# Linear attention before two expert layers: four buffers for loaded heads, and the queries' projection kept in one piece

### Which function is being tuned?

```python
def phi(x):
    proj = einsum('bhsd,df->bhsf', x, w_phi)
    proj = proj - max(abs(proj), axis=-1)
    return concatenate([exp(proj), exp(-proj)], axis=-1)
q_p, k_p = phi(q), phi(k)
kv = einsum('bhsf,bhsd->bhfd', k_p, v)
z = sum(k_p, axis=2)
num = einsum('bhsf,bhfd->bhsd', q_p, kv)
den = einsum('bhsf,bhf->bhs', q_p, z) + 1e-06
x = num / den            # then moe(x), then moe2 of that
```

### What was edited?

The buffer for queries and keys holds four pairs, one for each place in a batch, with a semaphore each; the values keep two. A load of a pair's queries and keys is issued once the pair four before it is projected, after the values' load of two pairs ahead. The queries' projection is issued whole, in front of the sums' transposes; before, it was cut into three parts (18, 16 and 2 matmuls), in front of the transposes, between these and the gate products, and behind the gate products. GpSimd's wait for the second layer's preset rows moves behind the first layer's fill.

```diff
-        qk = sba("qk", [P, 2, 2, S])
+        qk = sba("qk", [P, HP, 2, S])
...
-        s_qk = [[sem(f"s_{n}{i}") for i in range(2)] for n in ("q", "k")]
+        s_qk = [[sem(f"s_{n}{i}") for i in range(HP)] for n in ("q", "k")]
...
-            def load_pairs(first, last):
-                with sp.Fori(first, last) as two:
-                    for par in range(2):
-
-                        sp.wait_ge(s_proj[0], two * 2 + (par - 1))
-                        sp.wait_ge(s_proj[1], two * 2 + (par - 1))
-                        load_qk(two * 2 + par, par)
-                        sp.wait_ge(s_kv, two * 2 + (par - 1))
-                        load_v(two * 2 + par, par)
+            def load_four(first, last):
+
+                with sp.Fori(first, last) as four:
+                    for c in range(HP):
+                        sp.wait_ge(s_kv, four * HP + (c + 1))
+                        load_v(four * HP + (c + 2), c % 2)
+                        sp.wait_ge(s_proj[0], four * HP + (c + 1))
+                        sp.wait_ge(s_proj[1], four * HP + (c + 1))
+                        load_qk(four * HP + (c + 4), c)
...
             for c in range(PIECES):
-                load_pairs(pairs_loaded, pairs_loaded + 2)
-                pairs_loaded += 2
+                if c > 0:
+                    load_four(2 + c, 3 + c)
                 load_piece(sp, c, 0, 0)
...
             pool.wait_ge(s_pre[0], 16 * (E + 2))
-            pool.wait_ge(s_pre[1], 16 * (E + 2))
...
             send_fill(0)
+            pool.wait_ge(s_pre[1], 16 * (E + 2))
...
-                    ahead = (1 - par, b * (HP // 2) + ((p + 1) // 2 + 1))
+                    ahead = ((p + 1) % HP, b + (p + 1) // HP + 1)
                     if more:
                         project(1, i + 1, *ahead)
...
                     q_transpose(i, 2)
                     if more:
-                        project(0, i + 1, *ahead, range(0, 3))
+                        project(0, i + 1, *ahead)
                     kv_transpose(i)
-                    if more:
-                        project(0, i + 1, *ahead, range(3, RT))
                     kv_gate(i, p)
-                    if more:
-                        project(0, i + 1, *ahead, range(RT, RT + 1))
```

More of the change, by code:

```diff
@@ L46, in build_program @@
     RT = (S + P - 1) // P
+    HP = H // 2
     FULL = S // P
@@ L281, in build_program @@
         block = ctx.enter_context(nc.Block())
-        HP = H // 2
         BLOCKS = BANK // P
@@ L335, in _, with load_qk @@
         def _(sp):
-            def load_qk(i, par):
+            def load_qk(i, buf):
                 for which in (K_, Q_):
-                    sp.dma_start(qk[:, par, which, :], qk_in[which, bass.ds(i * P, P), :]).then_inc(s_qk[which][par], 16)
+                    sp.dma_start(qk[:, buf, which, :], qk_in[which, bass.ds(i * P, P), :]).then_inc(s_qk[which][buf], 16)
             def load_v(i, par):
@@ L359, in _ @@
             load_v(1, 1)
-            pairs_loaded = 1
-            load_pairs(pairs_loaded, pairs_loaded + 2)
-            pairs_loaded += 2
+            load_qk(2, 2)
+            load_qk(3, 3)
+            load_four(0, 1)
             sp.wait_ge(s_made, MADE)
@@ L367, in _ @@
                         sp.dma_start(routed[l][e * CAP + t * P:e * CAP + (t + 1) * P, :], nobody_row[:, :]).then_inc(s_pre[l], 16)
-                load_pairs(pairs_loaded, pairs_loaded + 1)
-                pairs_loaded += 1
+                load_four(1 + l, 2 + l)
             for c in range(PIECES):
-                load_pairs(pairs_loaded, pairs_loaded + 2)
-                pairs_loaded += 2
+                if c > 0:
+                    load_four(2 + c, 3 + c)
                 load_piece(sp, c, 0, 0)
-            load_pairs(pairs_loaded, HEADS // 4)
+            load_four(2 + PIECES, B - 1)
+            for j in range(HEADS // 2 - 2, HEADS // 2):
+                sp.wait_ge(s_kv, j - 1)
+                load_v(j, j % 2)
             def load_blocks(row, w, l):
@@ L1072, in _, with project @@
             t_ = nc.tensor
-            def project(which, i, par, loads, steps=range(RT + 1)):
+            def project(which, i, buf, loads, steps=range(RT + 1)):
                 start = isinstance(i, int) and i == 0
                 if steps[0] == 0:
-                    wait_alone(pe, s_qk[which][par], loads * 16)
+                    wait_alone(pe, s_qk[which][buf], loads * 16)
                     if which == 0 and not start:
@@ L1093, in project @@
                     for head, out_t, tokens in parts:
-                        last = t_.matmul(out_t, qk[HALVES[head], par, which, tokens], w_sb[HALVES[head], :], start=True, stop=True)
+                        last = t_.matmul(out_t, qk[HALVES[head], buf, which, tokens], w_sb[HALVES[head], :], start=True, stop=True)
                 if steps[-1] == RT:
```

### What does the profiler show before the change?

One profiled execution on the slowest core, in us unless ns is written; L12 is line 12 of the kernel. 1 busy time (PEld: TensorE's weight loads), 2 busy tenths in 40 slices (PEclk: granted clock), 3 DMA queues, 4 the chain that ended last, 5 costly groups with the idle time before them and its releaser, 6 DMA issues.

```text
span 1400.6 us, 38078 instructions
## 1 busy us (share of the span) xinstructions
PE 1314.9 (94%) x14833; PEld 1170.9 (84%) x14834; DVE 785.1 (56%) x1629; ACT 498.4 (36%) x733; POOL 188.2 (13%) x169
## 2 busy tenths in 40 slices
PE   7999889889858999999999999979999999999996
PEld 6878778678748989898889889969889889998985
DVE  5777667668766464637574664454355454355332
ACT  3545435435533233323443252232244331133111
POOL 1000110110334010101110101031111111010100
PEclk9999999999978999999999999989999999999998
DMA  4553342443325145152345151161342451234211
GB/s 120 167 165 111 126 140 81 129 137 81 100 91 203 51 145 173 41 165 87 106 157 165 33 165 47 30 236 55 114 161 82 161 169 57 88 118 148 60 32 37
DMA packets 128241, 158.84 MB, mean 113 GB/s; under 512 B 54028, under 2 KB 101260, under 8 KB 119952
## 3 DMA queue, kind: packets, MB, share of 16 engines
q1 hardware_dynamic: 116560, 124.01, 29.0%
q0 software_dynamic: 11440, 33.25, 6.2%
q10 hardware_dynamic: 144, 0.15, 0.0%
HBM read 118.72 MB, written 43.70 MB: 116 GB/s over the span
## 4 chain that ended last, share of the span: by engine, by line
PE 90%; issue 3%; DVE 3%; DMA 1%; ACT 1%; POOL 1%; SPq 0%; DVEq 0%; POOLq 0%; ACTq 0%
PE ps L1246 11%; PE ps L1248 10%; PE ps L1247 10%; PE ps L1260 10%; PE ps L1261 10%; PE ps L1262 10%; PE ps L1094 7%; PE ps L1155 5%; PE ps L1123 4%; PE ps L1106 3%; PE ps L1139 1%; PE ps L1118 1%; PE ps L1215 1%; PE ps L1151 1%; PE ps L1223 1%
## 5 line engine op out<-in xcount | busy, mean ns | idle before, releaser
L1246 PE MATMUL ps<-xT_hi,w_hi 128*128 128x256 f32 x1184 | 342.5, 289 | 22.1 <-DVE xT_lo L968 21.4
L1247 PE MATMUL ps<-xT_hi,w_lo 128*128 128x256 f32 x1184 | 336.9, 285 | 0.0
L1248 PE MATMUL ps<-xT_lo,w_hi 128*128 128x256 f32 x1184 | 336.8, 284 | 0.0
L629 ACT ACTIVATE hT_hi<-ps 128x512 fp32r<-128x512 f32 x148 | 88.4, 597 | 498.5 <-PE ps L1248 498.5
L1246 PEld LDWEIGHTS ps<-xT_hi,w_hi 128*128 128x128 f32 x1184 | 228.8, 193 | 26.4 <-issue 22.6
L980 DVE SCALAR_TENSOR_TENSOR hT_lo<-ps,hT_hi 128x512 fp32r<-128x512 f32 x148 | 102.1, 690 | 263.6 <-ACT hT_hi L629 258.2
L1260 PE MATMUL ps<-w_hi,hT_hi 128*128 128x512 f32 x592 | 232.4, 393 | 0.0
L1261 PE MATMUL ps<-w_lo,hT_hi 128*128 128x512 f32 x592 | 230.7, 390 | 0.0
L1262 PE MATMUL ps<-w_hi,hT_lo 128*128 128x512 f32 x592 | 230.3, 389 | 0.0
L1247 PEld LDWEIGHTS ps<-xT_hi,w_lo 128*128 128x128 f32 x1184 | 228.9, 193 | 0.9
L1248 PEld LDWEIGHTS ps<-xT_lo,w_hi 128*128 128x128 f32 x1184 | 228.8, 193 | 0.0
(11 more groups left out here) (174 smaller groups left out, 1697.7 us busy)
## 6 DMA issues: line engine op xcount, KB each, us to landing
w_raw<-w SPq DMA_DIRECT2D x64, 1024.0 KB, 6.8
xs<-routed SPq DMA_DIRECT2D x156, 128.0 KB, 3.1
qk<-qk_in SPq DMA_DIRECT2D x64, 288.0 KB, 3.5
vv<-v_in SPq DMA_DIRECT2D x32, 256.0 KB, 3.2
routed<-nobody_row SPq DMA_DIRECT2D x20, 264.0 KB, 3.6
v_last<-v_last_in SPq DMA_DIRECT2D x32, 64.0 KB, 2.8
xs<-routed SPq DMA_DIRECT2D x24, 64.0 KB, 3.4
out<-ys,id_i POOLq DMA_INDIRECT x44
```

The costliest lines, as they stand in the source:

```text
L629: a.activation(hT_hi[:, 2 * q:2 * q + 2, 0:w * P], h_block(q, w), ACT.Relu).then_inc(s_HThi[l], 1)
L1246: t_.matmul(o, hi[:, k, cols], xT_hi[:, k, 0:w * P], start=(k == 0), stop=False)
L1247: t_.matmul(o, lo[:, k, cols], xT_hi[:, k, 0:w * P], start=False, stop=False)
L1248: last = t_.matmul(o, hi[:, k, cols], xT_lo[:, k, 0:w * P], start=False, stop=(k == KT - 1))
```

### How long did it take before?

| what | value |
|---|---|
| median of three runs | 1404.42 us |
| profiled execution, its time | 1402.35 us |
| its span | 1400.6 us |
| TensorE matmuls, busy | 1314.9 us (94%) |
| VectorE, busy | 785.1 us (56%) |
| ScalarE, busy | 498.4 us (36%) |
| TensorE's share of the chain that ended last | 90% |
| heads' loads (288 KB each), median from issue to landing | 3.5 us |

### What happened to the run time?

Run time went up by 0.71%.

The changed kernel takes 1413.02 us (median of 8 runs, 1409.01 to 1418.14) against 1402.85 us before in the same rounds: a ratio of 1.0071, 95% interval 1.0058 to 1.0084, or 10.2 us. The profiled execution's span is 1409.2 us against 1400.6 us. The first matmul of the expert layers starts at 433.39 us, before at 424.88 us, so 8.5 of the 8.6 us lie in attention. The profiled execution of the changed kernel took 1410.86 us, 2.2 us under the median, so its trace shows less than the 10.2 us between the medians.

What follows compares the result with a forecast made beforehand. The prediction took TensorE to bound attention, paced in a short chain by ScalarE's and VectorE's copies. To 1404.4 us it added 14.6 us for the moved projection and took off 2 us for earlier loads: 1417 us, likely 1406 to 1424.

Steps and rivals of the forecast that it cites:

- the direction: Whole kernel: slower with chance 0.77, within 0.3% with 0.11, faster with 0.12.
- the first term: Attention stage: the projection moved in front of the chain costs 0.47 us in each of 31 pairs, 14.6 us.
- the second, 2 us given back: Batch loop's turns: earlier loads may leave less traffic there; 2 us allowed for that.
- The loss per pair: Steady attention stage: first part to numerators grows from 2.80 to 3.27 us, 0.47 us more, absorbed by nothing behind.
- 31 pairs times 0.47 us, 14.6 us: Attention: each of the 31 pairs that project ahead pays the full loss, 14.6 us in all.
- Earlier loads give 2 us back: Batch loop's turns: TensorE does not wait for loads, but less traffic there may return 2 us.
- the strongest way to the other side: Loop's turns: five stops are late transfers, four buffers remove most of 26.4 us, about 1395 us; any faster time 0.12.

### Why the direction and the range were right, and both terms of the sum were off

The main cause is the place of the queries' projection. With two buffers as before and only the projection put in one piece, the kernel took 1409.44 us, 6.5 us more (ratio 1.0047, 1.0033 to 1.0062), of the 10.2 us that the whole change costs. What is left, 3.7 us by subtraction, comes with the four buffers and their order of loads. The forecast sum was 14.6 - 2 = 12.6 us; that 10.2 us came near it is partly luck, since the first term was some 8 us too large and the second, 2 us given back, almost 6 us off the other way.

**The loss per pair: right.** The prediction said that the chain of sums' transposes, ScalarE's copy, gate products, VectorE's copy and numerators is bound by its copies, and that taking 18 matmuls out of its two waits and putting them in front costs 0.47 us per pair. The links stayed 0.98 and 1.02 us, TensorE now idles 0.55 and 0.40 us in them, and a plain stage (a pair with neither a loop turn nor the matmuls that count the rows' places at the experts) went from between 10.79 and 10.82 us to between 11.29 and 11.30 us. Nothing behind the chain took this up in these stages, as predicted. With the second wait left empty and the first one filled with 18 matmuls, the second link was still 1.02 us, the first one, then overfull, 1.18 us, and the time was no different from three parts in the same kernel (1408.71 against 1408.27 us). So it is not the idle time of a wait that is lost, but the matmuls that could have run in it: a stage shows 0.95 us of idle TensorE and is 0.5 us longer.

**31 pairs times 0.47 us, 14.6 us: the count failed.** The sum took every pair that projects ahead. In the traces 17 plain pairs pay, 8.1 us in all. In the third pair of batches 1 to 6 the ranks' matmuls (the counts of the rows' places) already stood in the second wait, and together with two matmuls of the projection they overfilled it (1.50 us from gate products to numerators). Without those two it is 1.04 us, and the stage stays at 11.3 us. With the ranks moved behind the numerators the missing loss came out: 1416.24 us, 3.2 us over the changed kernel's median, against 6 or 7 pairs at 0.47 us; the two intervals touch, but these stages went from 11.30 us to between 11.88 and 11.89 us. In the last batch TensorE waited 2.07 us for ScalarE before; after, this wait is 0.68 us: part of the loss falls into it, and pairs 29 to 31 took 1.8 us less than before. The five stages with a turn of the loop (the jump back to its start) differ by -1.3 to 2.3 us, mostly as TensorE's stops at the turns do. In the two traces the plain pairs sum to 8.1 us, pair 0 with the start to 1.1 us, the turns to 1.1 us, the last three to -1.8 us, together 8.5 us. The start's share need not be the projection's: with two buffers and three parts, as before, and only the preset rows late, the first numerators came at 22.96 us, later than the 22.94 us of the changed kernel. With the projection in one piece alone the turns' stages were 4.2 us shorter in sum than before, in one execution; the 6.5 us that it cost are thus less than the plain pairs' loss.

**Earlier loads give 2 us back: wrong, with the sign.** The prediction rightly held that TensorE does not wait for loads: the five stops are there with four buffers too (25.8 us after, 26.4 us before). That also settles the strongest way to the other side, by which four buffers would have removed most of these stops and made the kernel faster: four buffers alone, with the projection still cut, took 1408.27 us and not less than before. What was overlooked is in the diff: the second expert layer's preset rows (ten transfers of 264 KB) wait in SyncE's program behind a loop of four loads instead of two, and so go out at 101.5 us instead of 74.1 us, in front of the first turn. There their queue holds 94.5% of the DMA engines' time, and the stop is 4.84 us instead of 3.11 us; the stage takes 17.80 us instead of 15.48 us. All eleven traces bear this out: in the five with these transfers at the first turn the stop is 4.43 to 5.32 us and the stage 17.3 to 18.8 us, in the six others 3.04 to 3.80 us and 14.3 to 17.2 us. With these rows behind the loop the changed kernel's first turn took 14.63 us and its median was 1408.84 us, 4.2 us less than 1413.02 us and close to the 1409.44 us of the projection's place alone.

The price of these transfers is less certain than their presence at the turn. The ratio of that last run, 1.0057 (1.0037 to 1.0078), overlaps with the change's own; and the same late rows put into the kernel before lengthened the turn by 1.9 us but the time by only 1.1 us, with an interval down to nothing. So the 3.7 us that the projection's place leaves are the loads' part only by subtraction; the first turn is where the trace shows most of it, and its exact split is open.

**What stays open besides.** Four buffers with the projection in three parts cost 4 to 6 us in three arrangements of the preset rows (1408.27, 1408.99 and 1406.95 us). The costs of the two halves of the change, 6.5 and 5.4 us alone, therefore need not add up to 10.2 us. The traces of the kernels with four buffers and a cut projection have nine short stops inside a projection, 0.3 to 2.9 us long; no other kernel here has one. In the loop all five stand 15 matmuls into the projection of the stage of a batch's third pair, in the last batch all four 32 matmuls into one. The traces' packets tell more: each of the nine ends 1.2 to 1.6 us after a packet of 16 KB of the instruction queue has landed, and that packet came 8.9 to 11.1 us after the one before, where half of the packets in the loop follow within about 6 us. This points to TensorE waiting for its instructions there. With the preset rows two pairs earlier, the longest of these stops fell into their transfers (from 79 to 82 us their queue's share of the DMA engines was 102.6%). Why the instructions came late without such transfers too is open: it may lie in how the code is laid out, and no run here moved the code alone.

The Trainium skill, "Runtime: NRT & Kernel Launch", section "Instruction fetch mechanics", says that a taken branch whose target is outside the instructions held near the engine forces a DMA fetch before execution can go on. The trace agrees: the long stops fall at the loop's turns, 53 of the 55 in the eleven traces end 1.84 to 2.01 us after a packet of 16 KB of the instruction queue has landed, and the first turn's stop grows from 3.11 to 4.84 us where other transfers fill the DMA engines. The same section says that fetching along straight code is mostly hidden; here straight code stopped for up to 2.89 us in some kernels.

### What carries over to other kernels?

Work that can run while another engine copies, and fits there, is worth its own length when it is moved into that wait and costs it again when it is moved out; the idle time that the profile then shows is not the price. Here 18 matmuls in front of the chain cost 0.48 to 0.51 us per plain pair, beside 0.95 us of idle TensorE. Count the places one by one: where something else already fills the wait, the same move costs nothing. And when a loop of loads is reshaped, look at what else its engine issues in program order, since a bulk transfer that moves in front of a loop's turn lengthens the stop there.

### What did the hardware show that was not expected?

TensorE's granted clock after a stop of about three microseconds fell in some traces and not in others. With the preset rows behind the loop of the changed kernel, the next 36 matmuls behind a stop of 3.28 us took 1.34 us and the granted clock stayed at 1.00 from 102 to 116 us (the higher level, 2.4 GHz); behind one of 3.04 us in a kernel that differs in the place of ten transfers they took 2.44 us, the granted clock was 0.50 from 108 to 112 us (the lower level, 1.2 GHz), and the stage took 17.16 instead of 14.63 us. So the length of a stop alone does not tell its price.
